# ScalarE makes both squares in block 0, the one-slice steps move, and SyncE reads a table earlier

## What was changed

In block 0 ScalarE also makes the full-precision square, in place, behind the rounded one; VectorE only subtracts there. The blocks after it are as before. The two one-slice steps are the fourth and the seventh and no longer the second and the third; the order of the weights' pieces by step is unchanged. SyncE reads the first expert's count and start from the table before it waits for the pad row to land, and not after.

```diff
     if first:
-        return [(0, 1), (2,), (3,)] + [(j, j + 1) for j in range(4, NJ, 2)]
+        return [(0, 1), (2, 3), (4, 5), (6,), (7, 8), (9, 10), (11,), (12, 13), (14, 15)]
     return [(j, j + 1) for j in range(0, NJ, 2)]
...
             sp.wait_ge(table_ready, 1)
             pad(sp, 0, pad_first)
+            n, first = expert_table(sp, 0)
             sp.wait_ge(pad_first, 16)
             sp.wait_ge(row_out, 16 * QB * NB)
...
-            n, first = expert_table(sp, 0)
             with sp.Fori(0, n) as i:
...
                 nc.scalar.activation(h2[0][:, j % 2, :], r[:, j % 2, :], ACT.Square).then_inc(h_hi, 1)
+                if t == 0:
+                    act.wait_ge(h_hi, k)
+                    nc.scalar.activation(r[:, j % 2, :], r[:, j % 2, :], ACT.Square).then_inc(sq_done, 1)
...
                 dve.wait_ge(h_hi, k)
-                dve.tensor_tensor(r[:, j % 2, :], r[:, j % 2, :], r[:, j % 2, :], ALU.mult).then_inc(sq_done, 1)
+                if t > 0:
+                    dve.tensor_tensor(r[:, j % 2, :], r[:, j % 2, :], r[:, j % 2, :], ALU.mult).then_inc(sq_done, 1)
                 dve.wait_ge(sq_done, k)
                 dve.tensor_tensor(h2[1][:, j % 2, :], r[:, j % 2, :], h2[0][:, j % 2, :],
                                   ALU.subtract).then_inc(h_lo, 1)
```

## What the kernel has to compute

```python
# attention: q, k, v (4, 8, 768, 64); window 128, 4 sinks
keep = is_sink | in_window
scores = np.where(keep, scale * q @ k.T, -1e9)
a = softmax(scores)                       # rows
x = (a @ v) -> (3072, 512)
# MLP: w_in (512, 2048), w_out (2048, 512)
h = np.maximum(x @ w_in, 0.0)
x = h * h @ w_out
# experts: w1 (8, 512, 1024), w2 (8, 1024, 512)
logits = x @ w_gate
e_idx = argmax(logits); gate_w = softmax(logits)[e_idx]
eom = sigmoid(x @ w_output_gate)
for e in range(8):
    mask = e_idx == e
    ye = np.maximum(x[mask] @ w1[e], 0.0) @ w2[e]
    out[mask] = gate_w[mask] * eom[mask, e] * ye
```

## The kernel as it stood

| | before |
|---|---|
| median of 3 runs | 1102.84 us (1100.49 to 1104.69) |
| profiled execution | 1100.15 us, span 1098.7 us |
| TensorE matmul busy | 1077.3 us (98%) |
| VectorE busy | 688.2 us (63%) |
| ScalarE busy | 546.3 us (50%) |
| VectorE, 80 to 100 us | 17.36 of 20 us |
| ScalarE, 80 to 100 us | 14.36 of 20 us |
| granted clock, 66 to 76 us | 0.83 |

### One profiled run, no edit

How to read it: one execution, slowest core, us unless ns; L and a number is a source line. 1 busy time by engine, 2 the same in 40 slices (tenths; PEclk the granted TensorE clock), 3 DMA queues, 4 the chain that set the end, 5 groups by cost and what they waited for, 6 DMA issues and landing times.

```text
span 1098.7 us, 18093 instructions
## 1 busy us (share of the span) xinstructions
PE 1077.3 (98%) x5820; PEld 934.6 (85%) x5821; DVE 688.2 (63%) x1608; ACT 546.3 (50%) x1304; POOL 284.4 (26%) x448
## 2 busy tenths in 40 slices
PE   7989999999999999999999999999999999999998
PEld 5879899999989889989989989987788887788886
DVE  5788877876877876787786763655646222834222
ACT  5667664655564665465556443443645222733222
POOL 4623232423332332242333230104122000310010
PEclk9999999999999999999999999999999999999999
DMA  8434212221312131222131104325765111821110
GB/s 207 127 127 156 71 49 67 83 66 45 92 56 65 55 95 45 75 73 66 45 104 44 50 30 172 113 70 204 259 229 191 47 39 41 287 85 39 48 36 32
DMA packets 43914, 103.94 MB, mean 95 GB/s; under 512 B 10303, under 2 KB 17343, under 8 KB 43841
## 3 DMA queue, kind: packets, MB, share of 16 engines
q1 hardware_dynamic: 29184, 52.38, 16.3%
q0 software_dynamic: 11632, 39.62, 9.9%
q10 hardware_dynamic: 3024, 11.01, 3.2%
HBM read 87.75 MB, written 16.29 MB: 95 GB/s over the span
## 4 chain that ended last, share of the span: by engine, by line
PE 91%; DVE 5%; ACT 1%; DMA 1%; issue 1%; SPq 0%; POOL 0%; DVEq 0%; ACTq 0%; POOLq 0%
PE triple L791 23%; PE triple L805 23%; PE triple L1006 14%; PE triple L983 13%; PE double L715 3%; PE triple L762 3%; PE double L993 2%; PE triple L750 2%; PE double L820 2%; PE triple L727 1%; PE triple L961 1%; PE triple L993 1%; PE double L813 1%; DVE wset L1327 1%; PE double L741 1%
## 5 line engine op out<-in xcount | busy, mean ns | idle before, releaser
L791 PE MATMUL triple<-xthi,wset 128*128 128x384 f32 x1024 | 289.5, 342 | 0.7 <-DVE xtlo L1415 0.5
L805 PE MATMUL triple<-wset,h2hi 128*128 128x512 f32 x768 | 249.0, 406 | 0.0
L791 PEld LDWEIGHTS triple<-xthi,wset 128*128 128x128 f32 x1024 | 188.2, 188 | 6.0 <-DVE xtlo L1415 3.3
L1006 PE MATMUL triple<-wset,eht 128*128 128x512 f32 x672 | 175.0, 402 | 0.0
L791 PE MATMUL triple<-xtlo,wset 128*128 128x384 f32 x512 | 173.2, 338 | 0.0
L983 PE MATMUL triple<-wset,ext 128*128 128x512 f32 x672 | 166.6, 397 | 0.0
L805 PEld LDWEIGHTS triple<-wset,h2hi 128*128 128x128 f32 x768 | 137.7, 190 | 22.9
L1134 ACT ACTIVATE r<-triple 128x384 f32<-128x384 f32 x128 | 62.3, 486 | 183.9 <-PE triple L791 183.7
L805 PE MATMUL triple<-wset,h2lo 128*128 128x512 f32 x384 | 152.2, 396 | 0.0
L983 PEld LDWEIGHTS triple<-wset,ext 128*128 128x128 f32 x672 | 124.1, 188 | 25.6
L1006 PEld LDWEIGHTS triple<-wset,eht 128*128 128x128 f32 x672 | 122.0, 189 | 25.3 <-issue 0.5
(11 more groups left out here) (194 smaller groups left out, 1628.6 us busy)
## 6 DMA issues: line engine op xcount, KB each, us to landing
raw_qk<-qk SPq DMA_DIRECT2D x55, 454.0 KB, 3.3
stage<-w_exp POOLq DMA_DIRECT2D x48, 512.0 KB, 5.6
xg<-expert_rows SPq DMA_DIRECT2D x29, 257.0 KB, 2.7
raw_v<-v SPq DMA_DIRECT2D x55, 128.0 KB, 2.3
mlp_stage<-w_mlp ACTq DMA_DIRECT2D x13, 512.0 KB, 4.0
stage<-w_exp SPq DMA_DIRECT2D x8, 512.0 KB, 6.6
stage<-w_exp ACTq DMA_DIRECT2D x8, 512.0 KB, 3.7
raw_vs<-vs SPq DMA_DIRECT2D x8, 256.0 KB, 3.0
```

The costliest lines, as they stand in the source:

```text
L791: mm = pe.matmul(up[j % 2][:, 0:BT], w_in[:, a, j // 2, c, P * (j % 2):P * (j % 2) + P], xt[par][b][:, c, :], start=c == 0 and (a, b) == P ...
L805: mm = pe.matmul(acc[q][:, :], h2[a][:, j % 2, P * q:P * q + P], w_out[:, b, j, :], start=j == 0 and (a, b) == PASSES[0], stop=j == NJ - 1 ...
L1006: mm = pe.matmul(yps[:, :], eht[a][:, P * c:P * c + P], w2[par][:, b, c, :], start=c == 0 and (a, b) == PASSES[0], stop=c == FC - 1 and (a ...
```

## Expected

TensorE was taken to bound the kernel nearly everywhere; block 0's 4.2 us returned and 3.5 + 0.7 us lost come out even. Then 1102.8 - 0.7 - 0.8 = 1101.3 us, no change, range 1097.0 to 1105.0.

## On the chip

The kernel needs nearly the same time, 0.22% more.

The changed kernel took 1103.53 us (median of 22 runs, 1101.57 to 1109.13) beside 1102.70 us for the kernel before (22 runs); the ratio is 1.0022 with a 95% interval of 1.0012 to 1.0032. It is slower by 0.1 to 0.3%, where 1101.3 us had been forecast. The times of either kernel scatter in groups, and the medians lie closer together than the ratio says; the means are 1102.54 and 1104.56 us. The profiled execution has a span of 1100.9 us, 2.2 us over the one before.

A forecast was written before the change was run, and what follows sets the result against it.

The forecast's parts named there:

- 4.2 us can come back when these steps carry two slices.: Block 0, old one-slice steps: TensorE's waits of 0.62 and 2.21 us and 1.33 us of slow down matmuls return.
- About 2.21 - 0.47 = 1.7 us of wait behind each of the two new short steps.: Block 0, new one-slice steps: TensorE waits 1.7 us behind each, 3.5 us together, with VectorE's 0.47 us multiplication gone.
- One half of a clock loss, 0.7 us.: Block 0, new one-slice steps: besides the waits, half of a clock loss costs 0.7 us.
- Small waits at VectorE's crowded end of the block may give 0.7 us.: End of block 0, where VectorE is crowded: small waits may shrink for a gain of 0.7 us.
- I count 0.8 us: End of routing: SyncE's table reads leave the path to the next row load; 0.8 us gained of TensorE's 1.5 us wait.

## Review

### Why the prediction was wrong

The main cause: the moved steps made TensorE wait for two weight pieces that are split in the very step that uses them, 1.04 and 2.18 us, and moved the wait behind a short step to two places with 2.0 us each. With the steps alone moved the kernel took 1104.89 us beside 1100.82 (ratio 1.0029, 1.0014 to 1.0043); with only the squares moved to ScalarE 1099.66 us (0.9992, 0.9979 to 1.0005). Their product is 1.0021 and the whole change measured 1.0022; with intervals of 0.0014 to either side so close an agreement is in part luck. The measured 1103.53 us lies in the stated range, but the forecast was 1.5 us less than before and it became more.

- **"4.2 us can come back when these steps carry two slices."** The forecast put the waits of the old one-slice steps and the slow matmuls behind them at 4.2 us, and what the two-slice steps in their place would wait at nothing, without a reason. This step failed. The old waits and the slow matmuls did go, 4.57 us of waits and 3.48 - 2.15 = 1.33 us of clock, even more than forecast. But with two slices in the second step the down pass of its first slice comes in that step and no longer in the next, and its output-weight piece is split in that step too. VectorE gets to the piece only after the third tile's score and ScalarE's exponentials. In the changed kernel TensorE waited 1.04 us there, and 2.18 us in the third step, where two pieces are split. The table of pieces by step, left as it was, said so before any run. Splitting these pieces a step earlier removed both waits, 3.2 us; its time was 1.0000 of the kernel before (0.9981 to 1.0019), and the clock fell twice in its profiled execution. With one piece instead of two in the short steps as well the kernel took 1098.03 us beside 1100.82 (0.9978, 0.9965 to 0.9991).
- **"About 2.21 - 0.47 = 1.7 us of wait behind each of the two new short steps."** The mechanism was right, the size too small. The forecast took 0.47 us, the multiplication that VectorE lost, off the old 2.21 us; measured were 2.02 and 2.03 us. It also left out the waits for the probabilities in the short steps, 0.42 + 0.21 us in each. That is 5.3 us for the two steps instead of 3.5. With the steps moved and the square left on VectorE the waits behind them were 2.45 and 2.21 us, and those for the probabilities 0.53 and 0.52 us. So the lighter VectorE was worth 0.43 and 0.18 us, the third pass on ScalarE ahead of the probabilities' copy took back 0.1 us each time, and 0.33 and 0.07 us remained. With one piece in each short step instead of two the waits behind them were 1.00 and 0.90 us: most of such a wait is the two pieces.
- **"One half of a clock loss, 0.7 us."** In the profiled execution the granted clock stayed at 1.00 behind all four long waits, and the nine down matmuls behind the last took 2.09 us. This term of 0.7 us came out at nothing in that execution. Of the 22 runs, five took 1107.56 to 1109.13 us with a mean clock of 0.996 or 0.997, the others at most 1105.64 us with 0.998 or more, so some runs did lose the clock.
- **"Small waits at VectorE's crowded end of the block may give 0.7 us."** No such gain is seen: the two small waits that the timeline shows there were 0.19 and 0.37 us before and 0.20 and 0.37 us after. With the squares alone the stretch was 0.65 us shorter, but 0.30 us of that are waits ahead of 72 us, and the interval of the ratio (0.9979 to 1.0005) holds no change as well.
- **"I count 0.8 us", for the earlier row load at the end of routing.** The wait of 1.46 us for the row load went, but 24 us later TensorE waited 0.92 us for VectorE, which had waited for GpSimd's store of a result. With only the squares moved to ScalarE, and the table read late as before, the wait for the row load was gone too and TensorE waited 0.91 us for VectorE at the same place; so the one wait turns into the other without the early read, and what turns it stays open. The store was out 26.8 us behind the pad row's issue before (778.61 - 751.85) and 26.5 us after (780.95 - 754.43). From the first to the fifth row tile it was 55.94 us before and 55.39 us after; with the table read late it was 55.44 us where only the steps moved, and 56.61 us where only the squares moved, with a granted clock of 0.72 from 745 to 750 us. So no gain can be put down to the earlier read. It was not run by itself.

The forecast gain of 1.5 us rested wholly on these last two terms, and neither is seen. The balance of the profiled executions closes to 0.5 us: waits 8.53 - 4.57 = 3.96 us more, 1.33 us of slow matmuls less, 2.6 us; the stretch from block 0 to the experts grew by 2.16 us.

The section "Optimization Strategy" of the Trainium skill's page "Perfetto Trace Analysis" advises to find the gaps on the engine that limits and to ask which instruction releases each. The traces here agree: VectorE's subtraction of a weight piece ended 3.2 of the 8.5 us of gaps, and these were gaps that the new order opened.

### What to carry to other kernels

When work is regrouped into fuller steps, list for each consumer what it needs and in which step that is made; a producer that ran one step ahead before may now run in the same step. A step with less TensorE work should also carry less for the other engines: one weight piece less was worth 1.0 and 1.1 us. Taking 0.47 us of work off an engine that is about to wait for a score in any case bought 0.1 to 0.3 us at each short step, once the longer path on the other engine is counted.

### What the runs showed of the hardware

Waits of the same length did not always cost the clock. Behind a wait of 2.21 us the kernel before ran nine down matmuls in 3.48 us instead of 2.15, with a granted clock of 0.66 in those 5 us, a mix of the two levels of 2.4 and 1.2 GHz. Behind waits of 2.02 and 2.03 us the changed kernel stayed at 1.00, as did the one with only the steps moved behind 2.45 and 2.21 us; behind 2.04 and 2.03 us the kernel with the pieces split a step ahead fell to 0.69 and 0.76. What TensorE did before does not tell them apart either. In the kernel with the pieces ahead it had run for 24 us without a wait of 0.2 us up to the small waits that precede the first long one. In the changed kernel a wait of 2.18 us lay 14 us before the first, but before the second it had run for 24 us in the same way, and the clock stayed.

The section "HAM oscillation — how this bites in real kernels" of the Trainium skill's page "TensorE: Matmul & The Clock Gate" says that a wait between groups of matmuls can put the clock back, so that the next group starts slow. The trace before shows such a slow start (3.48 us behind 2.21 us of wait), the changed kernel's does not (2.09 us behind 2.03 us).

What decides whether the clock falls stays open, and so does how much of the 5 us between the two groups of runs of the kernel with the pieces ahead (1099.15 to 1099.79 and 1104.05 to 1105.40 us) it makes up. The one profiled execution of that kernel, from the slower group, also had a head of 43.53 us, against 40.59 us in the changed kernel's.
